# Two small sums of an attention stage moved from VectorE to GpSimd

**Profiler page.** The page is one execution under the profiler, slowest core; times in us unless marked ns, Lnnn a source line. Parts: engine busy times, 40 slices in busy tenths (PEclk is TensorE's granted clock), DMA queues, the critical chain, the costliest instruction groups (busy, mean ns, idle before and its releaser), DMA issues.

```text
span 1307.2 us, 29065 instructions
## 1 busy us (share of the span) xinstructions
PE 1238.2 (95%) x12194; PEld 1080.7 (83%) x12194; DVE 708.1 (54%) x1032; ACT 658.1 (50%) x1236; POOL 177.4 (14%) x163
## 2 busy tenths in 40 slices
PE   6899999999999998999999999999998999999996
PEld 5888888888888887888888888888887899999996
DVE  6999999999999987512112111121123543334442
ACT  8888888888888856122221212212221444333442
POOL 1000000000000000111231412314134111111111
PEclk9999999999999999999999999999999999999998
DMA  7125666655565435300020100000003333334443
GB/s 139 38 57 153 170 188 185 183 154 157 163 167 156 136 109 184 133 25 1 6 44 1 39 10 7 19 1 25 1 7 93 97 123 115 127 138 137 137 142 118
DMA packets 198690, 126.85 MB, mean 97 GB/s; under 512 B 159388, under 2 KB 178627, under 8 KB 198576
## 3 DMA queue, kind: packets, MB, share of 16 engines
q1 hardware_dynamic: 192656, 115.43, 30.1%
q0 software_dynamic: 4352, 9.47, 2.0%
q10 hardware_dynamic: 1568, 0.30, 0.1%
HBM read 73.04 MB, written 53.70 MB: 97 GB/s over the span
## 4 chain that ended last, share of the span: by engine, by line
PE 58%; issue 1%; POOL 0%; DMA 0%; DVE 0%; POOLq 0%; ACT 0%; ACTq 0%
PE m_a L1531 12%; PE m_x L1545 12%; PE m_b L1531 11%; PE e_y L1681 10%; PE e_h L1669 10%; PE m_tr L1566 1%; PE e_tr L1639 1%; PE m_tr L1559 1%; PE m_tr L1552 1%; PE m_x L1644 0%; PE m_a L1576 0%; DMA xs_scratch<-x2s,pos 0%; POOL xs_scratch L1326 0%; DMA xe<-xs_scratch 0%; POOL out L1361 0%
## 5 line engine op out<-in xcount | busy, mean ns | idle before, releaser
L1438 DVE TENSOR_TENSOR pr<-asb,m_b 128x512 f32<-128x512 f32 x72 | 49.5, 688 | 338.2 <-ACT asb L1250 338.2
L1250 ACT COPY asb<-m_a 128x512 f32<-128x512 f32 x72 | 42.3, 587 | 345.2 <-PE m_b L1531 345.2
L884 PE MATMUL score<-QK 96*64 96x32 f32 x5376 | 181.4, 223 | 13.4 <-DVE QK L665 5.3
L884 PEld LDWEIGHTS score<-QK 96*64 96x64 f32 x5376 | 169.2, 138 | 28.7 <-DVE QK L665 10.0
L665 DVE TENSOR_TENSOR QK<-QK,E 96x1536 f32<-96x1536 f32 x80 | 140.4, 1755 | 4.7 <-PE score L884 4.7
L1338 POOL TENSOR_TENSOR pl<-pr,ph 128x512 fp32r<-128x512 f32 x71 | 91.5, 1288 | 332.4 <-ACT ph L1256 332.4
L1501 DVE SCALAR_TENSOR_TENSOR hl<-e_h,hh 128x512 fp32r<-128x512 f32 x64 | 44.3, 691 | 147.8 <-ACT hh L1293 147.8
L1669 PE MATMUL e_h<-xeh,early 128*128 128x512 f32 x384 | 119.8, 390 | 0.2 <-DVE xel L1492 0.2
L844 PE MATMUL turn<-msk,arena 128*96 128x128 f32 x576 | 85.4, 283 | 24.6 <-ACT QK L388 12.2
L844 PEld LDWEIGHTS turn<-msk,arena 128*96 128x96 f32 x576 | 56.2, 126 | 43.1 <-ACT QK L388 18.9
L1545 PE MATMUL m_x<-ph,WH 128*128 128x512 f32 x216 | 88.3, 409 | 0.6 <-POOL pl L1338 0.6
(11 more groups left out here) (244 smaller groups left out, 2831.6 us busy)
## 6 DMA issues: line engine op xcount, KB each, us to landing
xs_scratch<-zeros SPq DMA_DIRECT2D x12, 3072.0 KB, 11.4
raw<-w SPq DMA_DIRECT2D x19, 1536.0 KB, 6.8
xe<-xs_scratch SPq DMA_DIRECT2D x8, 768.0 KB, 6.3
arena<-a_re SPq DMA_DIRECT2D x32, 144.0 KB, 2.8
arena<-k SPq DMA_DIRECT2D x32, 144.0 KB, 2.8
arena<-q SPq DMA_DIRECT2D x32, 144.0 KB, 3.0
vB<-v SPq DMA_DIRECT2D x64, 72.0 KB, 2.8
x_scratch<-y_sb SPq DMA_DIRECT2D x32, 144.0 KB, 2.9
```

Source lines behind the costliest of these rows:

```text
L884: last = pe.matmul(score[n % 2][CH * g:CH * g + CH, a * HALF:(a + 1) * HALF], KT[i][0:R2, h, c * CH:(c + 1) * CH], x, start=True, stop=True)
L1250: act.copy(asb[:, n % 2, :], ap_[n % 2][:, 0:TW]).then_inc(s["a_out"], 1)
L1438: dve.tensor_tensor(pr[:, n % 2, :], asb[:, n % 2, :], bp_[n % 2][:, 0:TW], ALU.mult).then_inc(s["prod_done"], 1)
```

**Starting point.**

- median of 3 runs: 1309.53 us (1309.41 to 1310.05)
- profiled execution, its own time: 1309.14 us
- its span: 1307.2 us
- PE busy: 1238.2 us (95%)
- DVE (VectorE) busy: 708.1 us (54%)
- ACT (ScalarE) busy: 658.1 us (50%)
- POOL (GpSimd) busy: 177.4 us (14%)
- 211 to 241 us, in the attention: PE, DVE, ACT, POOL busy: 27.75, 29.41, 25.78, 0.00 us

**Reference program.**

```python
mag = np.sqrt(a_re * a_re + a_im * a_im)
scale = np.minimum(mag, 0.999) / (mag + 1e-06)
a_re_n, a_im_n = (a_re * scale, a_im * scale)
for t in range(S):                       # S = 768, head_dim 48, 4 x 8 heads
    new_re = ar * S_re - ai * S_im
    new_im = ar * S_im + ai * S_re
    S_re, S_im = (new_re + k_t v_t, new_im)
    y[:, :, t] = q_t S_re
x = (x @ w_a) * (x @ w_b) @ w_out        # x: y as 3072 rows of 384
# then: softmax gate, argmax expert e, out = gate * (relu(x @ w1[e]) @ w2[e])
```

**Modification.** The sum of squares of units 2 to 15 and the half sums of units 1 to 15 are done on GpSimd, each behind a semaphore; unit 0 keeps its order, and unit 1 keeps its sum of squares on VectorE. ScalarE squares unit t+2 instead of t+3 in stage t, and the squares of unit 2 leave the prologue. GpSimd starts the sum of squares of unit t+2 when VectorE's update of level 2 of stage t is done. VectorE makes the signed angle with one product that raises `phase_set`, and its doubling of level 3 goes behind the level scores of level 3.

```diff
--- before.py
+++ after.py
@@ -177,7 +177,7 @@
 
         names = """const_in bias_set v_zeroed r_zeroed a_in0 a_in1 kq_in0 kq_in1 v_in0 v_in1 x_out0 x_out1
             squared rooted z_done h_done angle n_done cs_done turn_out r_twice r_wide y_out act_step
-            summed den_done r_done half_done phase_in phi_done rotated updated evacuated states dve_step
+            summed phase_set den_done r_done half_done phase_in phi_done rotated updated evacuated states dve_step
             scored last_out turned inc_done y_filled tri_set zeros_set zeros_out
             w_high w_low xin_in0 xin_in1 tr_filled xh_done xl_done
             re_in im_in abs_set side_set r_copied
@@ -466,7 +466,6 @@
                 rows_out("q", QT[0], 0, f)
             sides(1)
             reciprocals(1)
-            squares(2)
             for t in STAGES[2:]:
                 for g in both:
                     if live(t - 1):
@@ -493,8 +492,8 @@
                         act.wait_ge(s["updated"], update_no(t - 1, 2))
                     for f in range(4):
                         rows_out("r", RT[(t + 1) % 2], t + 1, f)
-                if live(t + 3):
-                    squares(t + 3)
+                if live(t + 2):
+                    squares(t + 2)
                 if live(t + 2):
                     sides(t + 2)
                 if live(t + 1):
@@ -537,6 +536,24 @@
             pool.tensor_copy(tri_b[:, 0, :], upto)
             pool.tensor_copy(tri_b[:, 1, :], tri[:, 1, :]).then_inc(s["tri_set"], 1)
 
+            def half_sums(u):
+                S = by_chunk(sg)
+                pool.wait_ge(s["phase_set"], u)
+                pool.wait_ge(s["turned"], fill_no["phase", u - 1, 1] + 1)
+                pool.tensor_tensor(pt, S[:, :, 0:4:2], S[:, :, 1:4:2], ALU.add).then_inc(s["phase_in"], 1)
+
+            def sums(u):
+                pool.wait_ge(s["squared"], u + 1)
+                pool.wait_ge(s["den_done"], u)
+                pool.tensor_tensor(m2, sx, sy, ALU.add).then_inc(s["summed"], 1)
+
+            for t in STAGES[2:]:
+                if live(t + 1):
+                    half_sums(t + 1)
+                if live(t + 2):
+                    pool.wait_ge(s["updated"], update_no(t, 4))
+                    sums(t + 2)
+
         @block.vector
         def _(dve):
             tt, stt = dve.tensor_tensor, dve.scalar_tensor_tensor
@@ -592,7 +609,10 @@
                 if u == 0 and h == 0:
                     dve.wait_ge(s["side_set"], 2)
                 dve.wait_ge(first_of("angle", h), u + 1)
-                turned_done.append(step(tt(of_head(sg, h), of_head(side, h), of_head(al, h), ALU.mult)))
+                if u:
+                    tt(sg, side, al, ALU.mult).then_inc(s["phase_set"], 1)
+                else:
+                    turned_done.append(step(tt(of_head(sg, h), of_head(side, h), of_head(al, h), ALU.mult)))
 
             def half_sums(u, h=None):
                 heads = slice(0, 2) if h is None else slice(h, h + 1)
@@ -771,15 +791,12 @@
                     residue(t + 1)
                     half_angle(t + 1)
                     decay(t + 1)
-                if t == 0:
-                    sums(2)
                 if L:
                     double(t, 1)
                     level_scores(t, 1)
                     update(t, 1)
                 if A2:
                     phase(t + 1)
-                    half_sums(t + 1)
                 if Y:
                     states(t - 1, 0)
                 if L:
@@ -788,12 +805,11 @@
                     update(t, 2)
                 if Y:
                     states(t - 1, 1)
-                if L:
-                    double(t, 3)
                 if A2:
                     reduced(t + 1)
                 if L:
                     level_scores(t, 3)
+                    double(t, 3)
                     update(t, 3)
                 if A2:
                     rotate(t + 1)
@@ -805,8 +821,6 @@
                 if L:
                     double(t, 5)
                     update(t, 5)
-                if live(t + 3):
-                    sums(t + 3)
 
         @block.tensor
         def _(pe):
```

**Estimate beforehand.** TensorE and ScalarE, running only just ahead of VectorE, were taken to bound the gain: 4 us from 14 stages, less 1 us for late cases, plus 0.5 us from the prologue; 1309.5 - 3.5 = 1306.0 us, range 1300.0 to 1310.5.

**After the run.** Change in run time: -0.23%.

The changed kernel takes 1306.7 us (median of 10 runs, 1304.51 to 1309.3) against 1309.83 us (10 runs, 1308.07 to 1312.52) of the kernel before beside it. The ratio is 0.9977 (95% interval 0.9967 to 0.9987): 3.1 us, 0.24% faster. The profiled execution took 1304.51 us and has a span of 1302.6 us.

A forecast was written before the change was run, and what follows sets the result against it.

The forecast's parts named there:

- The step on the phases: At ScalarE's rounding of the phases, 0.2 us of slack against VectorE 0.6 us early; gain about 0.15 us per stage.
- The step on the start of the stage: ScalarE's gapless work, increments and level scores behind them on TensorE let only about 0.15 of 0.75 us arrive.
- VectorE works back to back: In the attention part VectorE hardly idles: 0.5 us ahead of 15 executions of the sum of squares, whole run.
- Adding the two gains per leg: Phases and stage start together: 0.15 + 0.15 = 0.3 us per stage, over 14 stages 4 us.
- The deduction for a late GpSimd: Half sums on GpSimd fit barely before TensorE starts the phases; 1 us taken off for late cases.
- The start of the kernel: The square moved out of the prologue gives perhaps 0.5 us.
- The way to the other side: Shared memory reads slow GpSimd or VectorE, phases 0.4 us later in 15 stages, about 1312.5 us; slower by over 0.2%: 0.13.

**Why the forecast of a small gain was right, and where its steps missed.**

The forecast was 1306.0 us: 15.9 us of work taken off VectorE, 0.3 us per stage of it arriving, because TensorE and ScalarE run only just ahead. Measured were 1306.7 us against 1309.83.

**The main cause.** The gain is small because VectorE was busy for 98% of a stage (29.30 of 29.90 us), but the paths over TensorE and ScalarE were only 0.1 to 0.2 us shorter. Of 1.11 us taken off VectorE per stage, 0.86 us came back as three waits, and the stage went from 29.90 to 29.61 us. The waits are 0.47 us before the first keys (the product that opens the levels of a unit), for TensorE's scores; 0.29 us before the reduction (the product that takes the whole turns off the phases), for ScalarE's rounding; and 0.10 us right behind the reduction, for TensorE's next scores. The books of a stage: VectorE's busy time fell by 0.85 us (rows overlap at their borders, so it is less than 1.11), its idle time rose by 0.56 us, the three new waits less one of 0.29 us for the root of the magnitude that is gone. Leaving out another 0.6 us of VectorE's work in the stretch before the first keys changed nothing: that wait grew by 0.59 us and the stage stayed at 29.61 us. Leaving out 0.48 us of ScalarE's work in the same stretch did shorten it, to 29.45 us.

**The stage in three legs**, by the starts and ends of VectorE's rows, in us. The level 1 update ends the second leg.

| kernel | reduction to first keys | to the end of the level 1 update | to the reduction | stage |
|---|---|---|---|---|
| before | 13.07 | 10.51 | 6.32 | 29.90 |
| changed | 12.95 | 10.52 | 6.14 | 29.61 |
| changed, half sums back on VectorE | 12.95 | 10.51 | 6.16 | 29.62 |
| changed, sum of squares back on VectorE | 13.07 | 10.52 | 6.14 | 29.73 |

**The step on the phases: right in place and size, but the half sums were not needed for it.** It said that 0.2 us of slack is less than the 0.6 us by which VectorE would come early, gain about 0.15. Measured: 0.18 us in the third leg, a wait of 0.29 us for ScalarE's rounding. With the half sums put back on VectorE that wait vanished, and the leg still took only 6.16 us. So 0.16 of the 0.18 us came with the other part of the step, the doubling of level 3 moved behind the reduction: before the change it began at 229.41 and the reduction at 229.57, so it held 0.16 us of this leg. What the half sums would bring without the moved doubling was not measured.

**The step on the start of the stage: nearly right in size, one step off in place.** It named the increments and the level scores of level 1 as what the sum of squares would run into. They show no wait. The wait fell one step earlier, at the first keys, on the scores of level 0 behind ScalarE's copies of the queries. That leg gave 0.12 us where 0.15 were forecast. The rows for the right place were there in the trace before:

```profile
210.92 1.59 PE L884 MATMUL score<-QK 96*64 96x32 f32 x48
212.74 0.95 DVE L635 TENSOR_TENSOR QK<-QK,arena 96x768 f32<-96x768 f32 x1
```

The scores ended at 210.92 + 1.59 = 212.51, and VectorE began at 212.74, 0.23 us later. The same two of the changed kernel:

```profile
208.22 1.59 PE L898 MATMUL score<-QK 96*64 96x32 f32 x48
209.93 0.95 DVE L655 TENSOR_TENSOR QK<-QK,arena 96x768 f32<-96x768 f32 x1 [0.46 <-PE score L898]
```

Here VectorE does wait, and begins 0.12 us after the scores' end. So only 0.11 us was to be had before the change, with the sum of squares, 0.75 us, in front. The place that the forecast named was close behind: its scores now end at 216.15 + 1.59 = 217.74 and VectorE takes them at 217.84, 0.10 us later instead of 0.20.

**"VectorE works back to back": not quite.** The forecast read that from the row of the sum of squares alone. VectorE waited 0.29 us for the root of the magnitude in each undisturbed stage of the kernel before. That wait lay in the first leg and took in the doubling that was moved there: with the sum of squares back on VectorE and the doubling still moved, the leg is 13.07 us, as before the change.

**Adding the two gains per leg: it holds.** The forecast added 0.15 + 0.15. Measured: the first leg is 0.12 us shorter in both kernels that have the sum of squares on GpSimd, and unchanged with the sum back on VectorE; the third leg is 0.16 to 0.18 us shorter in all three kernels that have the doubling moved. The stage gains are 0.28 us with the sum of squares and the doubling moved, 0.17 us with the half sums and the doubling moved, and 0.29 us with all three. These don't add up only because the doubling is in each of them.

**The deduction for a late GpSimd: not needed.** The estimate was 0.5 to 0.6 us for the half sums, ending just in time; 0.593 us was measured, with 0.25 us to spare in the stage shown, and TensorE's phases show no wait for GpSimd in the whole run. The 1 us taken off for late cases did not occur.

**The start of the kernel: mis-sized, and not settled.** The forecast gave 0.5 us to the squares moved out of the prologue. At the first scan of stage 1 the changed kernel was 1.5 us ahead, of which 0.5 us was lost again near the end of the attention. With the sum of squares and those squares put back, that scan came at 73.52 us instead of 72.99, so about 0.5 us of the 1.5 belongs to them; where the rest comes from was not traced. One trace each is thin for this: in the kernel with VectorE's product cut the scan came at 76.34 us, where the granted clock from 0 to 76.34 us was 0.96 against 0.98 in the first 72.99 us of the changed kernel. The forecast's +0.5 and -1 us are as large as its distance to the measured median, so that it came within 0.7 us of it is in part luck.

**The way to the other side: real, but kept off by the placing.** The forecast warned of GpSimd and VectorE reading the same memory at once. The scan and the last state beside GpSimd's sum of squares took 1.14 and 0.30 us, as without it. With the sum of squares started 2.3 us earlier, beside a product of two SBUF operands, that product took 2.50 instead of 1.75 us, the stage 30.00 us, and the kernel 1312.65 us against 1311.02 us of the kernel before beside it (ratio 1.0017, 1.0002 to 1.0032): slower than before the change. The Trainium skill, in "SBUF — State Buffer", section "Who interferes with whom", says that a VectorE instruction with two inputs in SBUF contends with a GpSimd instruction that reads SBUF, and that one with at most one, outside the 2-port modes, does not. The trace agrees: 2.50 against 1.75 us for the product, and 1.14 against 1.14 us for the scan, which has one operand in SBUF and one in PSUM.

**What stays open.** The theory of the experiments, that ScalarE's unbroken run of work was the one thing behind the wait at the first keys, fell in part: lightening it by 0.48 us gave 0.16 us. VectorE's update of level 4 came next, 0.15 us behind. It ends 7.56 us after the reduction where it ended 7.30 us after it before the change, as the doubling of level 3 and the 0.10 us wait now lie between. The doubling was not put back by itself. The two traces differ by 4.6 us and the medians by 3.1 us; the executions spread with the granted clock, and what the difference is at one equal clock was not measured closely.

**What to carry to other kernels.**

An engine that is busy 98% of a stage is not by that the only limit: before work is moved off it, read for each of its instructions how long its input had been ready. In each leg of the loop the smallest of these slacks, not the work removed, bounded the gain here. Gains in different legs added (0.12 and 0.18 us), while two moves in one leg did not: with the doubling moved, moving the half sums too brought 0.02 us. When work goes to GpSimd, look at what VectorE reads beside it; here the same sum, 2.3 us earlier, beside a product of two SBUF operands instead of a scan with one operand in PSUM, turned the gain into a loss.

**What the runs showed of the hardware.**

VectorE's product of 96x1536 with both operands in SBUF grew from 1.75 to 2.50 us when GpSimd's sum of 128x576 had begun 0.53 us before it. GpSimd's sum still had 0.89 us to go, so most of that overlap was lost to VectorE, while the GpSimd instruction kept its length (1.42 against 1.41 us). The copy out of PSUM beside it was not slowed (0.57 us, and 0.56 us in the changed kernel with GpSimd idle).

VectorE's rows without a wait between them overlap by 0.08 us: the sum of 0.75 us took 0.67 us of the stage. A wait of 0.47 us cost 0.55 us, because the row behind it does not overlap the one before.

GpSimd's additions took 593 ns for 192 columns and 1403 ns for 576, that is (1403 - 593) / 384 = 2.1 ns per added column; VectorE's took 358 and 749 ns, 1.0 ns per added column. The Trainium skill, in "GPSIMD Engine Reference", section "3.1 Elementwise — side-by-side cycle accounting", gives 4497 and 2293 ns for an addition of 2048 fp32 columns, from which an estimate is 2.2 and 1.1 ns each, fixed part included; the trace is near both.
